# First tile's input projection in four blocks among the last head's scores, w_in split by ScalarE and GpSimd

## The diff under test

Five things change. VectorE's `split_w` goes; ScalarE makes the high part of w_in (`high_of_w_in`, in the steps of heads 28, 29, 30 and 30) and GpSimd the low part (`low_of_w_in`, in those of heads 29, 29, 30 and 30). `project_in` can do part of its four row blocks, and tile 0 is projected in four calls within the last head's own step. The low parts of w_out for the first four row blocks are one VectorE step earlier, and the last two stand behind `find_z(tile(0))`. The first z waits for the last split of v, no longer for the last weighted values. The written order in the steps of all four engines is cut at another place and partly permuted, and since the same steps make up the hardware loop this applies to every head.

```diff
+    W_IN_HIGH, W_IN_LOW = (-3, -2, -1, -1), (-2, -2, -1, -1)
...
+            def low_of_w_in(t):
+                pool.wait_ge(w_high_done, t + 1)
+                nc.gpsimd.tensor_tensor(wi_low[:, t, :], w_in_raw[:, t, :], wi_high[:, t, :].bitcast(fp32),
+                                        ALU.subtract).then_inc(wi_ready, 1)
...
+                if part in (6, 7, 8, 9) and last_head(n, W_IN_LOW[part - 6]):
+                    low_of_w_in(part - 6)
...
             def step(n):   # GpSimd
-                low_part(n - 1, 2)
-                low_part(n - 1, 3)
-                split_v(n)
-                split_k(n + 3)
+                begin_projections(n + 1, 0)
+                begin_projections(n, 6)
                 low_part(n, 0)
+                low_part(n, 1)
+                begin_projections(n + 1, 1)
+                begin_projections(n, 8)
+                begin_projections(n, 7)
                 if n.j % 2 == 0:
                     split_q(n + 4)
-                begin_projections(n + 1, 0)
-                low_part(n, 1)
-                begin_projections(n + 1, 1)
                 begin_projections(n, 2)
+                low_part(n, 2)
+                low_part(n, 3)
+                begin_projections(n, 9)
+                split_v(n + 1)
+                split_k(n + 4)
...
+            def high_of_w_in(t):   # ScalarE
+                if t == 0:
+                    act.wait_ge(w_loaded, 16 * KD)
+                    act.wait_ge(q_turned, NCH * HEADS // 2)
+                nc.scalar.activation(wi_high[:, t, :], w_in_raw[:, t, :], ACT.Copy).then_inc(w_high_done, 1)
...
+                if part in (6, 7, 8, 9) and last_head(n, W_IN_HIGH[part - 6]):
+                    high_of_w_in(part - 6)
...
-                    dve.wait_ge(pv_done, QT * HEADS)
+                    dve.wait_ge(v_split, HEADS)
                 nc.vector.tensor_scalar(z_sb[:, :], u_sb[:, :], mean_var[:, 0:1], rstd[:, 0:1],
                                         ALU.subtract, ALU.mult).then_inc(z_done, 1)
...
-            def split_w(t):
-                if t == 0:
-                    dve.wait_ge(w_loaded, 16 * KD)
-                    dve.wait_ge(q_turned, NCH * HEADS // 2)
-                raw = w_in_raw[:, t, :]
-                nc.vector.tensor_copy(wi_high[:, t, :], raw).then_inc(w_high_done, 1)
-                dve.wait_ge(w_high_done, t + 1)
-                nc.vector.tensor_tensor(wi_low[:, t, :], raw, wi_high[:, t, :].bitcast(fp32),
-                                        ALU.subtract).then_inc(wi_ready, 1)
...
-                if part in (6, 7, 8, 9) and last_head(n, -1):
-                    split_w(part - 6)
-                if part in range(10, 10 + KF) and last_head(n):
+                if part in range(10, 14) and last_head(n, -1) or part in range(14, 10 + KF) and last_head(n):
                     low_of_w_out(part - 10)
-                if part == 2 and last_head(n):
+                if part == 2 and last_head(n, -1):
                     low_x(tile(0))
...
             def step(n):   # VectorE, its second half after
+                scale_of_v(n + 2)
                 reduce_scores(n + 3, 4)
+                low_part(n + 1, 8)
                 begin_projections(n, 14)
                 begin_projections(n, 15)
                 normalize(n)
                 begin_projections(n + 1, 5)
+                reduce_scores(n + 3, 5)
                 reduce_scores(n + 3, 6)
+                low_part(n + 2, 0)
+                begin_projections(n, 16)
...
+                begin_projections(n, 17)
...
-            def project_in(x, c):
+            def project_in(x, c, first=0, end=KD):
...
-                for t in range(KD):
+                for t in range(first, end):
...
-                last.then_inc(h_done, 1)
+                if end == KD:
+                    last.then_inc(h_done, 1)
...
-                if part in (1, 2) and last_head(n):
-                    pe.wait_ge(smax_reduced, MAXIMA * HEADS)
-                    project_in(tile(0), part - 1)
+                if part in (1, 2, 6, 7) and last_head(n):
+                    if part == 1:
+                        pe.wait_ge(smax_reduced, MAXIMA * HEADS)
+                    half = int(part in (2, 7))
+                    project_in(tile(0), int(part in (6, 7)), half * KD // 2, (half + 1) * KD // 2)
```

More of the change, by code:

```diff
@@ L674, in step @@
             def step(n):
-                exp_full(n + 1, 0)
-                begin_projections(n, 0)
-                begin_projections(n, 10)
+                exp_full(n, 3)
+                place_k(n + 2, 0)
+                exp_high(n, 4)
+                exp_full(n, 4)
+                exp_high(n, 5)
+                begin_projections(n, 6)
+                begin_projections(n, 7)
+                exp_full(n, 5)
+                place_k(n + 2, 1)
+                begin_projections(n, 10)
+                begin_projections(n, 8)
+                exp_high(n, 6)
+                exp_full(n, 6)
+                begin_projections(n, 11)
+                exp_high(n, 7)
+                move_first_maxima(n + 1)
+                exp_full(n, 7)
+                place_k(n + 2, 2)
+                exp_high(n, 8)
+                exp_full(n, 8)
+                if n.j % 2 == 1:
+                    place_q(n + 3, 0)
+                begin_projections(n, 2)
+                begin_projections(n, 1)
+                begin_projections(n, 9)
+                begin_projections(n, 12)
                 if n.j % 2 == 1:
                     place_q(n + 3, 1)
+                begin_projections(n, 13)
+                exp_high(n + 1, 0)
+                exp_full(n + 1, 0)
+                begin_projections(n + 1, 0)
                 exp_high(n + 1, 1)
@@ L687, in step @@
                 exp_high(n + 1, 3)
[L688 to L710, removed]
             attention(act, step)
@@ L926, in step @@
             def step(n):
[L928 to L931, removed]
                 begin_projections(n, 2)
[L933 to L937, removed]
                 low_part(n + 1, 2)
-                begin_projections(n, 8)
                 reduce_scores(n + 2, 11)
                 reduce_scores(n + 2, 12)
-                begin_projections(n, 11)
                 low_part(n + 1, 4)
-                begin_projections(n, 9)
                 reduce_scores(n + 2, 13)
@@ L947, in step @@
                 reduce_scores(n + 3, 0)
+                reduce_scores(n + 3, 1)
+                begin_projections(n, 10)
+                begin_projections(n, 11)
+                low_part(n + 1, 6)
+                begin_projections(n, 12)
+                reduce_scores(n + 3, 2)
+                begin_projections(n, 13)
+                reduce_scores(n + 3, 3)
                 begin_projections(n, 3)
                 begin_projections(n, 4)
[L950 to L954, removed]
+                scale_of_v(n + 2)
                 reduce_scores(n + 3, 4)
-                begin_projections(n, 13)
-                scale_of_v(n + 2)
+                low_part(n + 1, 8)
                 begin_projections(n, 14)
                 begin_projections(n, 15)
[L960 to L963, removed]
                 normalize(n)
                 begin_projections(n + 1, 5)
+                reduce_scores(n + 3, 5)
                 reduce_scores(n + 3, 6)
+                low_part(n + 2, 0)
+                begin_projections(n, 16)
+                reduce_scores(n + 3, 7)
+                reduce_scores(n + 3, 8)
+                row_vmax(n + 3)
+                begin_projections(n, 17)
+                reduce_scores(n + 3, 9)
+                reduce_scores(n + 3, 10)
             attention(dve, step)
@@ L1138, in bound_v @@
                                  start=True, stop=True).then_inc(v_bounded, 1)
-            def project_in(x, c):
+            def project_in(x, c, first=0, end=KD):
                 cols = slice(c * FH, (c + 1) * FH)
-                if c == 0:
+                if c == 0 and first == 0:
                     pe.wait_ge(x_low_done, x.count(lambda t: t + 1))
@@ L1181, in step @@
             def step(n):
[L1183 to L1187, removed]
+                score(n, 6)
                 score_for_max(n + 1, 9)
-                score(n, 6)
+                turn_k(n + 2, 0)
                 score(n, 7)
                 score_for_max(n + 1, 10)
-                turn_k(n + 2, 0)
-                weigh_values(n - 1, 3)
                 weigh_values(n - 1, 4)
+                weigh_values(n - 1, 5)
+                score_for_max(n + 1, 11)
                 score(n, 8)
                 score(n, 9)
-                score_for_max(n + 1, 11)
+                weigh_values(n - 1, 6)
+                begin_projections(n, 1)
                 score_for_max(n + 1, 12)
-                weigh_values(n - 1, 5)
-                weigh_values(n - 1, 6)
-                weigh_values(n - 1, 7)
                 score(n, 10)
@@ L1205, in step @@
                 turn_k(n + 2, 1)
+                weigh_values(n - 1, 7)
```

(33 more changed lines are left out.)

## The program it belongs to

```python
# q, k, v: 4 x 8 heads, 1152 rows, 64 columns; w_in 512x1024, w_out 1024x512
q_pool = q.reshape(B, H, S // 2, 2, D).mean(axis=3)
scores = scale * np.matmul(q_pool, k.transpose(0, 1, 3, 2))
scores = scores - np.max(scores, axis=-1, keepdims=True)
attn = np.exp(scores)
attn = attn / (np.sum(attn, axis=-1, keepdims=True) + 1e-09)
x = np.matmul(attn, v)            # then the 8 heads side by side: 2304 x 512
h = x @ w_in
e = np.exp(h - np.max(h, axis=-1, keepdims=True))
solu = h * e / (np.sum(e, axis=-1, keepdims=True) + 1e-09)
ln = (solu - mean(solu)) / np.sqrt(var(solu) + 1e-06) * g_ln
return ln @ w_out
```

## Baseline

| | |
|---|---|
| time, median of 3 runs | 718.93 us (717.83 to 722.02) |
| profiled execution: time, span | 719.07 us, 717.3 us |
| PE busy | 670.3 us (93%) |
| PEld busy | 589.5 us (82%) |
| DVE busy | 570.9 us (80%) |
| ACT busy | 463.2 us (65%) |
| POOL busy | 408.6 us (57%) |
| chain that ended last | PE 64%, DVE 18%, issue 7%, ACT 3%, DMA 3%, SPq 3% |

### One profiled run, no edit

The page is one execution under the profiler, slowest core; times in us unless marked ns, Lnnn a source line. Parts: engine busy times, 40 slices in busy tenths (PEclk is TensorE's granted clock), DMA queues, the critical chain, the costliest instruction groups (busy, mean ns, idle before and its releaser), DMA issues.

```text
span 717.3 us, 20757 instructions
## 1 busy us (share of the span) xinstructions
PE 670.3 (93%) x7176; PEld 589.5 (82%) x7176; DVE 570.9 (80%) x1152; ACT 463.2 (65%) x842; POOL 408.6 (57%) x375
## 2 busy tenths in 40 slices
PE   4789999999999999999999999888999999999996
PEld 3588888889889889898898898776888888888884
DVE  8779998999999999999999989867656565667552
ACT  2578988789889889898898898753222222223321
POOL 5489898797898898988988975621100101010000
PEclk9999999999999999999999999979999999999999
DMA  5655665566466566657666743411010101010011
GB/s 178 169 128 124 154 154 119 126 146 153 117 143 155 134 129 153 148 116 156 167 163 170 162 93 72 127 39 31 16 31 15 29 15 29 15 29 16 18 27 29
DMA packets 92100, 71.61 MB, mean 100 GB/s; under 512 B 67872, under 2 KB 67872, under 8 KB 92064
## 3 DMA queue, kind: packets, MB, share of 16 engines
q1 hardware_dynamic: 91840, 71.12, 43.2%
q10 hardware_dynamic: 224, 0.00, 0.0%
HBM read 32.51 MB, written 4.72 MB: 52 GB/s over the span
## 4 chain that ended last, share of the span: by engine, by line
PE 64%; DVE 18%; issue 7%; ACT 3%; DMA 3%; SPq 3%; DVEq 1%; POOL 0%; POOLq 0%; ACTq 0%
PE h_ps L1153 13%; PE y_ps L1280 12%; PE st_ps L1093 9%; PE smax_ps L1070 7%; PE st_ps L1094 7%; DVE chunk_max L787 6%; DVE p_low L817 4%; PE pv_ps L1118 4%; PE pv_ps L1123 3%; PE pv_ps L1119 3%; DVE p_low L813 3%; SPq L344 3%; DMA qT<-neg_max 2%; PE zt_ps L1260 2%; PE tr_ps L1024 2%
## 5 line engine op out<-in xcount | busy, mean ns | idle before, releaser
L787 DVE TENSOR_REDUCE chunk_max<-smax_ps 128x1 f32<-128x384 f32 (+1 forms) x442 | 228.8, 536 | 25.1 <-PE smax_ps L1070 23.0
L606 ACT ACTIVATE p_high<-st_ps 128x576 f16<-128x576 f32 x288 | 187.9, 653 | 55.4 <-PE st_ps L1094 52.5
L502 POOL TENSOR_TENSOR p_low<-p_pool,p_high 128x576 f16<-128x576 f32 x128 | 177.2, 1397 | 50.4 <-ACT p_pool L626 50.4
L1118 PE MATMUL pv_ps<-v_parts,p_high 128*128 128x65 f16 x1440 | 150.9, 195 | 3.4 <-DVE x_all L853 2.3
L1119 PE MATMUL pv_ps<-v_parts,p_high 128*128 128x64 f16 x1440 | 148.9, 193 | 0.0
L1118 PEld LDWEIGHTS pv_ps<-v_parts,p_high 128*128 128x128 f16 x1440 | 124.6, 99 | 17.9 <-issue 3.9
L523 POOL TENSOR_TENSOR rstd<-spread,neg_half 128x1 f32<-128x1 f32 x18 | 9.9, 551 | 209.8 <-DVE spread L879 209.8
L1119 PEld LDWEIGHTS pv_ps<-v_parts,p_high 128*128 128x128 f16 x1440 | 127.4, 98 | 0.0
L1123 PE MATMUL pv_ps<-v_parts,p_low 128*128 128x65 f16 x1152 | 126.2, 195 | 0.0
L1123 PEld LDWEIGHTS pv_ps<-v_parts,p_low 128*128 128x128 f16 x1152 | 107.9, 98 | 0.0
L1093 PE MATMUL st_ps<-qT,odd_kT 128*128 128x288 f32 x288 | 89.9, 325 | 11.2 <-DVE p_low L817 6.6
(11 more groups left out here) (106 smaller groups left out, 1567.3 us busy)
## 6 DMA issues: line engine op xcount, KB each, us to landing
k_raw<-in_k SPq DMA_DIRECT2D x32, 288.0 KB, 3.5
q_raw<-in_q SPq DMA_DIRECT2D x16, 576.0 KB, 4.2
v_raw<-in_v SPq DMA_DIRECT2D x32, 288.0 KB, 2.9
qT<-qT SPq DMA_DIRECT2D x16, 288.0 KB, 3.8
even_kT<-even_kT SPq DMA_DIRECT2D x16, 288.0 KB, 3.2
k_pair<-even_kT SPq DMA_DIRECT2D x32, 144.0 KB, 3.7
odd_kT<-odd_kT SPq DMA_DIRECT2D x16, 288.0 KB, 3.3
k_pair<-odd_kT SPq DMA_DIRECT2D x32, 144.0 KB, 3.5
```

What stands on the lines that cost most here:

```text
L502: nc.gpsimd.tensor_tensor(low_of(r, t), p_pool[:, s, :], high_of(r, t), ALU.subtract).then_inc(pool_low, 1)
L606: nc.scalar.activation(high_of(r, t).rearrange("p (g c) -> p g c", g=2), scores_of(n, t), ACT.Exp, scale=SM_SCALE)
L787: nc.vector.reduce_max(chunk_max[:, m.j % 2, j, c:c + 1], maxima_bank(m, o)[:, 0:wide], AX.X).then_inc(smax_reduced, 1)
L1118: nc.tensor.matmul(sums, high, v_parts[:, r, t, D:VW], start=(t == 0), stop=False)
```

## Measured

About level: a run takes 0.44% more time than it did.

| | before | after |
|---|---|---|
| median of 12 runs | 720.15 us | 723.31 us |
| ratio after/before | | 1.0044 (95% interval 1.0027 to 1.0062) |
| profiled execution: time, span | 719.07 us, 717.3 us | 725.50 us, 723.7 us |

What follows compares the result with a forecast made beforehand. VectorE's w_in splits were taken to hold up TensorE at the end of the heads; 8.6 us idle time plus 1.9 us faster matmuls, less 3.5 us given back, takes 718.9 us to 712 us, range 706 to 718.

Steps and rivals of the forecast that it cites:

- What bounds the end of the heads: Last head's scores to first z: VectorE's w_in splits (3.1 us casts, 7.7 us subtractions) hold up TensorE; neither matmul nor ScalarE saturated.
- 8.6 us of idle time: TensorE, last head's scores to first z: idle 2.5 + 3.1 us in two stretches, 3.0 us waiting for z.
- forecast gain of 7 us: End of the heads: 10.5 us of gains, 3.5 us taken as given back, so 718.9 us becomes 712 us.
- ScalarE's copies of w_in: Last heads: four added copies of 128x1024 on ScalarE, estimated at 0.8 to 1.1 us each, counted against the gain.
- GpSimd's subtractions: Last heads: four added subtractions on GpSimd, at least 1.9 us each, counted against the gain.
- z did still wait for the last normalisation: Start of the first z: it still waits for the last normalisation, counted against the gain without its own size.
- the two gains in the sum: End of the heads: 8.6 us of TensorE idle time within reach and 1.9 us from faster matmuls, together 10.5 us.
- The faster matmuls: First projection's 24 matmuls on TensorE: 0.319 us each, at y's rate of 0.241 us they save another 1.9 us.
- the 10.5 us of the sum: End of the heads: 8.6 us of idle time plus 1.9 us from faster matmuls, before 3.5 us given back.
- the 3.5 us set aside as given back: End of the heads: taken off for ScalarE's four copies, GpSimd's four subtractions and z waiting for the last normalisation.
- the way to the other side: All 32 heads: new order makes TensorE wait 0.4 us more each, 13 us, ending at 725 us; slower by over 0.5%: 0.09.

## Review

### Why the prediction failed: the end gained, and the loop lost more

**Main cause.** The changed kernel is 0.44% slower because the re-cut order of the four engines makes each of the heads in the hardware loop 0.50 us longer (14.31 us instead of 13.81 us, measured over 12 heads that hold nothing of the projections). Between the stores of head 0 and head 25 that is 10.2 us, against 9.3 us gained from there to the first z. With the order of before kept up to head 27 on all four engines, and the new order, the new splits and the four blocks only behind it, a head took 13.80 us again and the kernel 713.3 us, 1.04% faster than before (interval 0.6% to 1.5%).

**What bounds the end of the heads: right.** The prediction held that VectorE's splits of w_in kept TensorE waiting for score banks, with 8.6 us of idle time and a reduced clock to be had. After, the clock stayed at 1.00 through this stretch (0.94 before), and the time from head 25 to the first z fell from 90.3 to 81.0 us. The forecast gain of 7 us from this end was 9.3 us in the trace. In the kernel that changed the end alone it was 8.5 us in the trace, about 1 us of changing over between the orders included, and 6 to 7.5 us in the measured time (by the medians and by the ratio). That the end as a whole gains is shown. How much of it comes from w_in's splits and how much from the other moves at the end is not, as no run made one of them alone.

**The terms of the sum.** ScalarE's copies of w_in took 1.09 us each (estimated at 0.8 to 1.1), GpSimd's subtractions 2.38 us (at least 1.9). They made these heads no longer than the new order does anyway (1.8 us from head 25 to head 29). z did still wait for the last normalisation, as foreseen: it starts 4.19 us behind that store in both kernels. The projection's matmuls on the chain fell from 0.319 to 0.247 us, near the 0.241 us that was counted on, and the granted clock over them rose from 0.72 to 1.00. But the two gains in the sum had the wrong sizes. Of the 8.6 us of idle time within reach only 4.6 us went: between head 25 and the first z TensorE's idle time fell from 9.5 to 4.9 us. The faster matmuls, put at 1.9 us for 24 of them, gave 4.7 us, because the others in this stretch ran at the higher clock as well. That 4.6 + 4.7 = 9.3 us came so near the 10.5 us of the sum is partly luck, and the 3.5 us set aside as given back were more than was missing.

**The step that failed.** The sum ended with the end of the heads; the changed order in the loop was given no term, and appeared only as the way to the other side ("0.4 us more per head, 13 us, 725 us"), with a chance of 0.09 for slower by over 0.5%. This is what happened: 0.50 us per head, 723.3 us. The profile before had the facts for a higher chance: in the loop TensorE was busy 97 to 98% of the time and VectorE 93%, so that an order had little to gain and some 25 heads to lose in. Here a shift of 0.50 us per head, which can't be read from the diff, outweighed the 9.3 us won at the end, which is passed once.

**What the 0.50 us are made of.** One part is shown. In every second head VectorE's copy of 64x2 maxima fell beside a GpSimd subtraction and ended only with it, after 0.92 us instead of 0.27 us. Written as a reduction it took 0.15 us, a head 0.17 us less, and the kernel 717.4 us (0.995 of before, instead of 1.0044). The same edit in the kernel before moved nothing: 0.9986 (0.9962 to 1.001). The Trainium skill, "SBUF — State Buffer", section "Who interferes with whom", says that a VectorE copy that can use two ports and a GpSimd instruction exclude one another for the whole instruction, that two SBUF inputs also meet GpSimd's reads, and that a `tensor_reduce` never does. The traces agree: the copy ends 0.02 to 0.03 us behind GpSimd's instruction, the subtraction with both inputs in SBUF takes 0.75 to 1.80 us, that with one input in PSUM 0.75 us on average in both kernels, the reduction 0.15 us throughout.

**What stays open.** The other 0.33 us per head. The two-input subtractions account for 0.2 us of VectorE's busy time per head (1.113 against 1.014 us, twice in a head), but no run took that away by itself. In the traces TensorE waits for row maxima instead of score banks; a different placing of the queries' transposes made it worse (14.44 us), and so did GpSimd's query split put back (14.48 us). TensorE, VectorE or ScalarE alone in the old order gave 15.68, 15.39 and 15.52 us; GpSimd alone was not run. So putting back any one of these three orders does not restore the head of 13.8 us, and putting back all four does. Which moves in them cost the 0.33 us is not shown.

**Behind the first z.** In the profiled executions this stretch was 3.5 us longer after. Of this, 0.7 us belong to the change: the last two low parts of w_out now stand between the first z and the second, which are 10.74 instead of 10.06 us apart in every kernel with the new end. The other 2.8 us lie behind the last z, where the granted clock fell to 0.50 for some microseconds. Other kernels with the same end took as long there as the kernel before (12.8 us), so these are not shown to come from the change; in the medians the whole difference is 3.2 us. Another 2.1 us of the profiled pair lie ahead of the store of head 0, where the kernels spread over several microseconds, and stay unexplained.

### What to carry to other kernels

A pipelined order that is shared by a loop and by the seam behind it should be judged for each apart: find the period of the loop from one recurring instruction in both traces, before looking at the seam. An improvement of the seam can be kept without touching the loop, by running the loop in its old order and handing over only then; here that made the difference between 0.4% slower and 1% faster. And where VectorE and GpSimd are both near 90% busy, it is worth writing a tiny SBUF-to-SBUF copy on VectorE as a reduction: that gave 0.17 us per head in the new order here, and cost nothing in the old.

### What was unexpected of the hardware

- A copy of 64x2 elements, 0.17 us where GpSimd's instruction was just ending, took 0.90 to 0.93 us beside a GpSimd subtraction of 128x576. In the 12 heads of either kernel, all 18 copies that took over 0.2 us ended 0.01 to 0.04 us behind a GpSimd instruction. As a reduction over an axis of length one it took 0.150 us in every case.
- In this kernel the four engines' orders are more tightly coupled than their waits suggest. The listed waits of TensorE in the loop are some tenths of a microsecond each, but putting one engine back to an order that ran at 13.81 us per head with its old partners gave 15.4 to 15.7 us with the new ones.
- Making VectorE 2.5 us less busy in 12 heads of the old order changed their time by 0.1 us, while 4.3 us less in the new order gave 2.1 us: the same engine at 93% busy was not the pace in one order and partly was in the other.
